# Moving a weight subtraction from VectorE to GpSimd in the prologue of a convolution and rational FFN kernel

**Profiler page.** One profiled execution on the slowest core, in us unless ns is written; L12 is line 12 of the kernel. 1 busy time (PEld: TensorE's weight loads), 2 busy tenths in 40 slices (PEclk: granted clock), 3 DMA queues, 4 the chain that ended last, 5 costly groups with the idle time before them and its releaser, 6 DMA issues.

```text
span 1313.0 us, 19353 instructions
## 1 busy us (share of the span) xinstructions
PE 1305.6 (99%) x6975; PEld 1182.1 (90%) x6975; DVE 1185.7 (90%) x851; ACT 1251.0 (95%) x1075; POOL 1060.2 (81%) x691
## 2 busy tenths in 40 slices
PE   9999999999999999999999999999999999999999
PEld 7889999999999999999999999999999999998998
DVE  8899898988989989989899899899898898899887
ACT  6999999999999999999999999999999999999997
POOL 5788888888888888888888888888888888888423
PEclk9999999999999999999999999999999999999999
DMA  8755445446454555455554545544545545444333
GB/s 270 162 118 136 117 102 111 117 117 137 97 125 96 118 132 117 102 111 117 117 136 98 124 96 119 133 117 102 111 117 117 135 98 126 91 114 102 84 73 73
DMA packets 36575, 153.95 MB, mean 117 GB/s; under 512 B 4048, under 2 KB 10960, under 8 KB 36560
## 3 DMA queue, kind: packets, MB, share of 16 engines
q0 software_dynamic: 19152, 102.38, 39.7%
q1 hardware_dynamic: 16976, 51.27, 11.5%
q10 hardware_dynamic: 432, 0.12, 0.0%
HBM read 38.80 MB, written 12.58 MB: 39 GB/s over the span
## 4 chain that ended last, share of the span: by engine, by line
PE 95%; POOL 2%; ACT 1%; DVE 1%; DMA 1%; issue 1%; POOLq 0%; ACTq 0%
PE ops L904 49%; PE hps L894 43%; PE hps L841 1%; POOL second_row L381 1%; POOL second_row L435 1%; DMA den<-beta 1%; PE hps L953 0%; PE hps L847 0%; ACT den L639 0%; ACT num L649 0%; ACT beta L642 0%; PE ops L967 0%; DVE num L792 0%; DVE num L798 0%; DVE gate L774 0%
## 5 line engine op out<-in xcount | busy, mean ns | idle before, releaser
L904 PE MATMUL ops<-wo,gate 128*128 128x192 f32 x4072 | 692.6, 326 | 1.2 <-DVE gate L774 1.1
L904 PEld LDWEIGHTS ops<-wo,gate 128*128 128x128 f32 x4072 | 671.3, 190 | 18.4 <-issue 1.5
L792 DVE SCALAR_TENSOR_TENSOR num<-num,coef,hps 128x1536 f32<-128x1536 f32 (+1 forms) x192 | 313.1, 1631 | 105.2 <-ACT num L649 104.2
L774 DVE SCALAR_TENSOR_TENSOR gate<-num,coef,den 128x1536 f32<-128x1536 f32 x191 | 396.3, 2075 | 1.6 <-ACT den L612 0.7
L365 POOL TENSOR_TENSOR conv_row<-conv_row,prod 128x768 f32<-128x768 f32 x145 | 315.1, 2173 | 11.4
L798 DVE SCALAR_TENSOR_TENSOR num<-num,coef,hps 128x1536 f32<-128x1536 f32 (+1 forms) x192 | 314.2, 1637 | 6.8
L362 POOL TENSOR_TENSOR prod<-xwin,taps 128x768 f32<-128x768 f32 x174 | 312.5, 1796 | 2.3
L649 ACT ACTIVATE num<-hps,coef 128x1536 f32<-128x1536 f32 (+1 forms) x192 | 269.3, 1402 | 0.0
L609 ACT ACTIVATE den<-den 128x1536 f32<-128x1536 f32 x191 | 259.0, 1356 | 3.5 <-DMA den<-beta 3.3
L612 ACT ACTIVATE den<-den 128x1536 f32<-128x1536 f32 x191 | 257.3, 1347 | 5.1
L405 POOL DMA_DIRECT2D den<-beta x127 | 112.0, 882 | 166.9 <-ACT beta L642 158.0
(11 more groups left out here) (81 smaller groups left out, 855.0 us busy)
## 6 DMA issues: line engine op xcount, KB each, us to landing
den<-beta POOLq DMA_DIRECT2D x127, 768.0 KB, 5.8
xwin<-in_x_windows SPq DMA_DIRECT2D x32, 960.0 KB, 4.7
out<-out_sb SPq DMA_DIRECT2D x31, 384.0 KB, 5.9
taps_raw<-in_weight_gen SPq DMA_DIRECT2D x31, 112.0 KB, 5.5
second_row<-second_row POOLq DMA_DIRECT2D x5, 384.0 KB, 5.2
wo<-in_w_out SPq DMA_DIRECT2D x1, 1536.0 KB, 12.7
gate<-in_w_in SPq DMA_DIRECT2D x2, 640.0 KB, 8.3
gate<-in_w_in SPq DMA_DIRECT2D x2, 384.0 KB, 9.6
```

What stands on the lines that cost most here:

```text
L774: dve.scalar_tensor_tensor(slot(gate, g), slot(num, g), coef[:, 0:1], slot(den, g), ALU.add, ALU.mult).then_inc(gate_ready, 1)
L792: dve.scalar_tensor_tensor(slot(num, g), slot(num, g), coef[:, 2:3], h_of(q), ALU.add, ALU.mult).then_inc(num2_ready, 1)
L904: last = pe.matmul(ops[:, j // 2, (j % 2) * D:(j % 2 + 1) * D], gate[:, g % GATE_RING, n * COLS + j * P:n * COLS + (j + 1) * P], wo[:, c, ...
```

**Starting point.**

| what | us |
|---|---|
| median of 3 runs | 1315.69 |
| lowest, highest | 1314.82, 1316.06 |
| the profiled execution's own time | 1314.83 |
| its span in the profile | 1313.0 |
| TensorE busy | 1305.6 (99%) |
| ScalarE busy | 1251.0 (95%) |
| VectorE busy | 1185.7 (90%) |
| GpSimd busy | 1060.2 (81%) |

**Computes.**

```python
# attention part: softmax over 7 taps, then a causal convolution per head (8 heads of 24)
w = softmax(weight_gen)                       # (4, 4096, 8, 7)
x = einsum('bshk,bskhg->bshg', w, windows(x)) # (16384, 192) after a reshape
# rational FFN
h = x @ w_in                                  # 192 -> 2048
P = a[0] + a[1] * h + a[2] * h2 + a[3] * h3   # h2 = h*h, h3 = h2*h
Q = 1.0 + abs(b[0]) * abs(h) + abs(b[1]) * h2
out = (P / (Q + 1e-06)) @ w_out               # 2048 -> 192
```

**Change tried.** GpSimd makes the low part of piece 3 (128x1280, the weights of groups 4 and 5), which VectorE made before, and does it at the place in the first tile where it made group 0's low part (128x768). Group 0's low part is made one group later in GpSimd's order, behind the issue of group 2's accumulating DMA. VectorE and TensorE wait on a semaphore of the new piece before they use or overwrite what belongs to it.

```diff
+            def last_wi_lo_piece():
+
+                units = PIECE_UNITS[3]
+                pool.wait_ge(wi_hi_ready, PIECES)
+                pool.tensor_tensor(wi_lo[:, :, units], wi_raw(3), wi_hi[:, :, units].bitcast(F32),
+                                   ALU.subtract).then_inc(last_wi_lo_ready, 1)
...
                     if first and q == 1:
+                        last_wi_lo_piece()
+                    if first and q == 2:
                         first_wi_lo_piece()
...
-                    if first and q in (2, 3):
-                        dve.wait_ge(wi_lo_ready, q)
+                    if first and q == 2:
+                        dve.wait_ge(wi_lo_ready, 2)
+                    if first and q == 3:
+                        dve.wait_ge(last_wi_lo_ready, 1)
...
                         first_lo_part1(1, ops[:, 1, :], 4)
-                        wi_lo_piece(3)
...
-                    if first and n == 0:
-                        pe.wait_ge(wi_lo_ready, min(q - 1, PIECES - 1))
+                    if first and n == 0 and q < PIECES:
+                        pe.wait_ge(wi_lo_ready, q - 1)
+                    if first and n == 0 and q >= PIECES:
+                        pe.wait_ge(last_wi_lo_ready, 1)
```

More of the change, by code:

```diff
@@ L176, in conv_rational_ffn @@
         first_wi_lo_ready = sem("first_wi_lo_ready")
+        last_wi_lo_ready = sem("last_wi_lo_ready")
         first_chunk_ready = sem("first_chunk_ready")
```

**Outcome.** The edit hardly moved the run time (+0.13%).

The changed kernel took 1317.14 us median (1316.65 to 1317.96, 22 runs), the kernel before 1315.66 us (1314.66 to 1316.17, 22 runs). The ratio is 1.0013, 95% interval 1.0007 to 1.0019: slower by 1.5 us, clear of noise, within 0.2%.

What follows compares the result with a forecast made beforehand. Bound: first-tile waits through GpSimd's order and group 3's DMA to TensorE. Issue 3.3 us later, slip 1.9 to 3.3 us by landing, middle 2.5 us, almost nothing from VectorE, no later gain: 1318.2 us, range 1316.0 to 1319.9.

Steps and rivals of the forecast that it cites:

- What bounds the first tile: First tile: waits run through GpSimd's program order, group 3's accumulating DMA, ScalarE and VectorE to TensorE at 68.18 us.
- TensorE has no gap after 70 us: From about 70 us TensorE never idles, so only first-tile waits move the time and no later gain follows.
- Group 3's issue 3.3 us later: GpSimd, first tile: the larger subtraction delays group 3's DMA issue from 43.64 us to near 46.9 us.
- The landing: Group 3's DMA lands after 7.1 us (slip 3.3 us) or the median 5.8 us (1.9 us); middle taken, 2.5 us.
- the low case: Group 3's DMA takes the median 5.8 us, landing near 52.7 us, so the chain slips by 1.9 us.
- The move taken as neutral: GpSimd, first tile: group 0's 2.14 us, now behind group 2's issue, still lies ahead of group 3's at 43.64 us.
- VectorE's 2.38 us worth almost nothing: VectorE at 31.95 us: freed 2.38 us gains almost nothing, since the next numerator needs ScalarE's linear term, ending 37.40 us.
- The other side that the prediction named: First tile: less GpSimd-VectorE disturbance, DMA queue swallows the later issue, slip vanishes, earlier gate shows: 1315.2 us; faster 0.04.

**Why the prediction held, and where it was off.**

**The main cause of the outcome** is the issue of group 3's accumulating DMA in the first tile. GpSimd issues it in program order behind all its own work, and the large subtraction that it took over from VectorE makes that issue 2.9 us later (19.0 instead of 16.1 us after group 1's issue). ScalarE can then start on that group 6.05 us after the issue instead of 7.17 us, so its inverse starts 1.8 us later, and in the trace TensorE is 1.8 us later at the operation for which it waits at the end of this chain, near 70 us. The kernel took 1317.14 us against 1315.66 us, 1.0013 (1.0007 to 1.0019). Memsets alone, put ahead of that issue with VectorE's work left as it was, made it 2.6 us later and the kernel 1.16 us slower; VectorE's gate of group 1, for which TensorE stood 1.54 us in the changed kernel, then took its old 1.28 us. Over the seven kernels whose clock stayed at full speed the time goes with the start of that inverse: 23.3 us after group 1's issue gave 1315.7 us, 24.3 gave 1316.3, 24.8 to 25.0 gave 1316.7 to 1317.1 us. Starts at 21.9 and 22.2 us both gave 1314.2 us: in these two kernels TensorE no longer stood idle for it, and the chain that ended last doesn't run through that DMA.

**The size: forecast 2.5 us, measured 1.5 us.** The measured time lies near the lower end of the stated range of 1316.0 to 1319.9 us; the mechanism was right, and most of its sizes were too large.

**What bounds the first tile: right.** The path was said to go through GpSimd's order, group 3's DMA, ScalarE and VectorE to TensorE at 68 us. The 1.78 us that the inverse lost are found again, 1.78 us, at that same TensorE operation. That TensorE has no gap after 70 us held for the kernel before, but not for the changed one: its profiled execution has one of 0.56 us at 91.67 us, behind an accumulating DMA of tile 1, and the kernel with memsets in place of its small subtraction one of 0.41 us. The other kernels have none there. What causes it is open.

**Group 3's issue 3.3 us later: right in kind, 0.4 us too much.** The piece was sized at 3.57 us, by scaling 128x768 in 2.14 us; it took 3.25 us. By its own sizes the prediction should have said 3.5 or 3.6 us, the whole of the new piece, and it doesn't say why it took 3.3. Group 2's issue slipped 0.82 us instead of 1.4: the subtraction cost 1.1 us more there and the two products of tile 2's convolution behind it 0.3 us more, but the product ahead of the issue, no longer beside VectorE's first gate, ended 0.6 us sooner. The 128x768 subtraction, now between the two issues, cost 2.08 us, as it was counted.

**The landing: the step that was mis-sized.** The prediction gave two cases, the old 7.1 us (slip 3.3 us) and the median 5.8 us (slip 1.9 us), and took the middle, 2.5 us. The DMA landed 6.03 us after its issue, and the slip was 1.78 us. The runs show what goes with it: with 6.9 to 7.6 us between the issues of groups 2 and 3 ScalarE could start on group 3 after 5.9 to 6.1 us (four kernels), with 4.9 to 5.2 us between them after 7.1 to 7.2 us (three kernels), with 5.5 us after 6.8 us. The change makes that distance 7.0 us, so the low case, a slip of 1.9 us and 1317.6 us, should have been the forecast. That its 1.9 us come so near to the 1.78 us measured is in part luck: the issue came 0.4 us less late and the landing took 0.2 us more than in that case.

**The move taken as neutral: wrong.** The prediction said that group 0's subtraction lies ahead of group 3's issue all the same, and looked no further. Moved alone it made the kernel 1.35 us faster (ratio 0.9989, interval 0.9980 to 0.9998; 0.8 us between the two profiled executions): group 2's DMA goes out 2.2 us sooner, and group 3's, issued when it was before, lets ScalarE start 5.85 us after its issue instead of 7.17 us. The other part alone, with both subtractions ahead of group 2's issue, made it 4.9 us slower; there 24 matmuls took 3.0 us more, at 1.2 GHz after TensorE had stood 3.18 us. So the whole loss, and more, comes from giving the piece to GpSimd; the move pays part of it back.

**VectorE's 2.38 us worth almost nothing: right on its own path, incomplete.** The next numerator waited for ScalarE with or without it, and TensorE's wait for the first gate only gave way to one for a numerator. But with that subtraction left out the two products that GpSimd makes beside it took 3.04 instead of 4.30 us, and the kernel 1314.21 us against 1315.69 (0.9985 to 1.0003, so not clear of 1). In the changed kernel this gain didn't show, as the first gate moved into the place of the subtraction and the two products took 4.56 us.

**The other side that the prediction named** was that GpSimd and VectorE disturb each other less and the queue swallows the later issue. Both happened in part, the first for the 0.6 us of one product, the second for 1.1 of the 2.9 us; the slip didn't vanish.

**What the held-up gate costs.** That VectorE's gate of group 1 took 4.22 us instead of 1.28 us adds nothing to the time as far as the profiled execution of the changed kernel shows. ScalarE stood idle for 2.06 us before the inverse of group 3, waiting for the DMA, so it was not late from the gate; between the issues of groups 2 and 3 GpSimd took 7.02 us, of which the small subtraction took 1.78 us from its start to that of the next operation, and the 5.24 us left are the 5.22 us of the kernel that had this subtraction behind both issues and a gate of 2.25 us; and TensorE stood idle again, for 0.78 us, at the operation near 70 us where the chain of the DMA arrives. The medians leave 0.4 us for it, the difference between the changed kernel and the one with memsets and VectorE's work left as it was, where the issue also came 0.3 us sooner. A run that frees this gate in the changed kernel is missing: with memsets in place of the small subtraction the gate still took 3.97 us.

**What to carry to other kernels.**

An engine that issues transfers in program order pays for every operation ahead of an issue, even at 81% busy: work offloaded to it should stand behind the issue that the rest waits for. Where two transfers follow each other, count the distance between their issues as well as the later one's issue; here sending the first 2.2 us sooner brought the second in 1.3 us sooner. And see where the gain ends: once TensorE no longer waited for the transfer, an earlier one was worth nothing more. Last, look in both directions when two engines slow each other: what is taken off one may first of all free the other.

**What the runs showed of the hardware.**

VectorE's gate (two tensors read from SBUF) and GpSimd's two-input products take turns. In the changed kernel GpSimd's first product of a pair ran from 33.17 us for 1.54 us, its undisturbed time, to 34.71:

```profile
33.17 1.54 POOL L436 TENSOR_TENSOR second_row<-xwin,taps 128x768 f32<-128x768 f32 x1
```

The gate, issued at 33.72 us, ended at 36.33 us, 1.62 us after that, where it takes 1.72 us undisturbed; the second product ended at 37.73 us, 1.40 us after the gate. The Trainium skill says of this, in "SBUF — State Buffer", section "SBUF: two separate sides", that the port pair shared by VectorE and GpSimd is held for the whole instruction and the other engine blocks; the numbers here agree.

VectorE can lose its turn: the gate of group 1, 1.28 us by itself, took 4.22 us and ended 1.1 us after the second of two GpSimd operations that followed each other directly. With group 0's subtraction behind group 3's issue it took 2.25 us, ending 1.1 us after one product, behind which GpSimd stood idle for 0.30 us. With both subtractions ahead of group 2's issue it took 4.12 us: GpSimd issued a DMA and went on to the next product without standing idle. Beside memsets it took 1.28 us in one kernel and 3.97 us in another, with a product behind them in both; why is open.

Group 3's accumulating DMA of 768 KB let ScalarE start 5.85 to 7.24 us after its issue: later (6.75 us or more) where it was issued 5.5 us or less behind the previous one of its size, sooner (6.1 us or less) at 6.9 us and more. The distance isn't all of it: in tile 1 the same kind of DMA, 6.3 us behind the previous one, let ScalarE start after 6.72 us in the kernel before and after 7.48 us in the changed one. What makes the difference there is open.
